# A third token buffer in the attention and Fourier stage of a fused attention and two-MLP kernel, with the mean and epsilon moved into the square root and GpSimd's product in four pieces

### Which function is being tuned?

```python
kv  = einsum('bhsd,bhse->bhde', k, v)
out = einsum('bhsd,bhde->bhse', q, kv)
x   = out / sqrt(mean(out * out, -1) + 1e-6) * g_norm      # heads side by side: (B, S, 512)

u   = x + real(fft(fft(x, axis=1), axis=2))
un  = (u - mean(u)) / sqrt(var(u) + 1e-6)
x2  = u + relu(un @ moe_w1) @ moe_w2

u2  = x2 + (x2^T @ U @ V)^T                                # token mixing, rank 32
out = u2 + relu(u2 @ moe2_w1) @ moe2_w2
```

### What was edited?

Batch b writes its tokens into one of three buffers (b % 3) where it had two, and its normalising waits for the store of batch b - 3. The multiplication of the sum of squares by 1/64 and the addition of epsilon move from a VectorE instruction into the scale and bias of ScalarE's square root. GpSimd's product with g_norm is issued as four instructions of 256 columns for each group where it was one of 1024. For the last batch, the unit of weight combinations is summed before the transform is added, and its two splits come earlier in the orders of ScalarE and VectorE. The mixing's second product reads all 128 rows of its operands. Semaphores for the stores are counted by buffer, and later readers of the memory wait for the new ones.

```diff
@@ buffers @@
-    x_sb = at("x_sb", a0, [PT, 2, 2 * NT, D])
+    x_sb = [at(f"x_sb{r}", a0 + 12288 * r, [PT, 2 * NT, D]) for r in range(2)]
+    x_sb.append(at("x_sb2", a0 + 81248 + 30720 + 12288, [PT, 2 * NT, D]))
-    ms_sb = at("ms_sb", a0 + 79808, [PT, 2, 2 * H])
+    eps_sb = at("eps_sb", a0 + 79808, [PT, 1])
@@ SyncE, store_u @@
-                    sp.dma_start(u_batch[b, :, g, :], x_sb[:, b % 2, 2 * g:2 * g + 2, :]).then_inc(
-                        last_stored if b == B - 1 else u_stored[g], 16)
+                    sp.dma_start(u_batch[b, :, g, :], x_sb[b % 3][:, 2 * g:2 * g + 2, :]).then_inc(u_stored[b % 3], 16)
@@ TensorE, mix @@
-                nc.tensor.matmul(ps[:, :], vp_lo[0:64, u, :], gt_sb[0:64, P, :], start=False, stop=True).then_inc(mix_done, 1)
+                nc.tensor.matmul(ps[:, :], vp_lo[:, u, :], gt_sb[:, P, :], start=False, stop=True).then_inc(mix_done, 1)
@@ ScalarE @@
             def root(b, g):
-                act.wait_ge(meaned, NT * b + g + 1)
-                nc.scalar.activation(rms_sb[:, g % 2, :], ms_sb[:, g % 2, :], ACT.Sqrt).then_inc(rooted, 1)
+                act.wait_ge(summed, NT * b + g + 1)
+                nc.scalar.activation(rms_sb[:, g % 2, :], ss_sb[:, g % 2, :], ACT.Sqrt, bias=eps_sb[:, :],
+                                     scale=1.0 / HD).then_inc(rooted, 1)
@@ ScalarE, after the last step @@
             deviation(0)
+            split_unit_hi(UNITS[7])
...
-            split_unit_hi(UNITS[7])
             copy_seq(B - 1, (0, 1))
@@ VectorE @@
             def sums(b, g):
...
-                dve.wait_ge(summed, NT * b + g + 1)
-                nc.vector.tensor_scalar(ms_sb[:, g % 2, :], ss_sb[:, g % 2, :], 1.0 / HD, EPS, ALU.mult, ALU.add).then_inc(meaned, 1)
-
-            def normalise(b, g, stored):
+
+            def normalise(b, g):
...
-                if stored:
-                    dve.wait_ge(u_stored[g], 16 * (b - 1))
+                if b >= 3 and g == 0:
+                    dve.wait_ge(u_stored[b % 3], 16 * NT * (b // 3))
@@ VectorE, end of phase1_step; the split stood after statistics(1) @@
                 split_unit_lo(UNITS[b - 1])
+                if not more:
+                    split_unit_lo(UNITS[b])
@@ GpSimd @@
             def weigh(b, g):
...
-                x = x_sb[:, b % 2, 2 * g:2 * g + 2, :].rearrange("p m (h e) -> p (m h) e", h=H)
-                nc.gpsimd.tensor_tensor(x, x, gn_sb[:, :].unsqueeze(1).to_broadcast([PT, 2 * H, HD]),
-                                        ALU.mult).then_inc(x_ready, 1)
+
+                for m in range(2):
+                    for n in range(2):
+                        x = x_sb[b % 3][:, 2 * g + m, 256 * n:256 * (n + 1)].rearrange("p (h e) -> p h e", h=H // 2)
+                        last = nc.gpsimd.tensor_tensor(x, x, gn_sb[:, :].unsqueeze(1).to_broadcast([PT, H // 2, HD]), ALU.mult)
+                last.then_inc(x_ready, 1)
...
+                if b == B - 1:
+                    sum_unit(UNITS[b])
                 for t in range(NT):
                     add_transform(b - 1, t)
-                sum_unit(UNITS[b])
+                if b < B - 1:
+                    sum_unit(UNITS[b])
```

More of the change, by code:

```diff
@@ L304, in build_program @@
         kv_summed, kv_copied = sem("kv_summed"), sem("kv_copied")
-        att_done, squared, summed, meaned = sem("att_done"), sem("squared"), sem("summed"), sem("meaned")
+        att_done, squared, summed, eps_set = sem("att_done"), sem("squared"), sem("summed"), sem("eps_set")
         rooted, inverted, scaled, x_ready = sem("rooted"), sem("inverted"), sem("scaled"), sem("x_ready")
@@ L309, in build_program @@
         sin_done, ds_ready, row_fixed = sem("sin_done"), sem("ds_ready"), sem("row_fixed")
-        u_added, u_stored = sem("u_added"), [sem(f"u_stored{g}") for g in range(NT)]
-        last_stored = sem("last_stored")
+        u_added, u_stored = sem("u_added"), [sem(f"u_stored{r}") for r in range(3)]
         step = sem("step")
@@ L458, in load_in @@
                 if q < NCH:
-                    for i in range(NT):
-                        sp.wait_ge(u_stored[i], 16 * 2)
+                    sp.wait_ge(u_stored[0], 16 * NT)
+                    sp.wait_ge(u_stored[1], 16 * NT)
                 elif g < NS:
-                    for i in range(NT):
-                        sp.wait_ge(u_stored[i], 16 * (B - 1))
-                    sp.wait_ge(last_stored, 16 * NT)
+                    for i in range(3):
+                        sp.wait_ge(u_stored[i], 16 * NT * len(range(i, B, 3)))
                 else:
@@ L548, in load_res @@
                     sp.wait_ge(in_turned, NCH)
+                else:
+                    sp.wait_ge(u_stored[2], 16 * NT * 2)
                 sp.dma_start(res_sb[j][:, :], u_tile[2 * g + j // CH, :, j % CH, :]).then_inc(res_loaded[j], 16)
@@ L1010, in _ @@
             copy_kv(0, first=True)
+            act.wait_ge(eps_set, 1)
             square(0, 0, True)
@@ L1079, in read @@
                     elif k == 0:
-                        for i in range(NT):
-                            act.wait_ge(u_stored[i], 16 * (B - 1))
+                        act.wait_ge(u_stored[0], 16 * NT * 3)
                     nc.scalar.activation(h_block("22", k), both(M1_PAIR[k]), ACT.Copy).then_inc(act_read, 1)
@@ L1094, in read @@
                     elif k == 0:
-                        act.wait_ge(last_stored, 16 * NT)
+                        act.wait_ge(u_stored[1], 16 * NT * 3)
                     nc.scalar.activation(h_block("12", k), both(S_PAIR[k]), ACT.Relu).then_inc(act_read, 1)
@@ L1197, in _ @@
             nc.vector.memset(warm_sb[:, :], 0.0).then_inc(warm_zeroed, 1)
+            nc.vector.memset(eps_sb[:, :], EPS).then_inc(eps_set, 1)
             nc.vector.memset(kv_sb[:, :, :], 0.0).then_inc(kv_zeroed, 1)
@@ L1210, in normalise @@
                 dve.wait_ge(inverted, NT * b + g + 1)
-                if stored:
-                    dve.wait_ge(u_stored[g], 16 * (b - 1))
+                if b >= 3 and g == 0:
+                    dve.wait_ge(u_stored[b % 3], 16 * NT * (b // 3))
                 for m in range(2):
                     nc.vector.tensor_tensor(
-                        x_sb[:, b % 2, 2 * g + m, :].rearrange("p (h e) -> p h e", h=H),
+                        x_sb[b % 3][:, 2 * g + m, :].rearrange("p (h e) -> p h e", h=H),
                         att_ps[2 * (g % 2) + m][0:PT, :].rearrange("p (h e) -> p h e", h=H),
@@ L1223, in fold @@
                     dve.wait_ge(folded, NT * b + g)
-                nc.vector.tensor_tensor(eo_sb[:, 0, :], x_sb[:, b % 2, 2 * g, :], x_sb[:, b % 2, 2 * g + 1, :],
+                nc.vector.tensor_tensor(eo_sb[:, 0, :], x_sb[b % 3][:, 2 * g, :], x_sb[b % 3][:, 2 * g + 1, :],
                                         ALU.add).then_inc(eo_ready, 1)
-                nc.vector.tensor_tensor(eo_sb[:, 1, :], x_sb[:, b % 2, 2 * g, :], x_sb[:, b % 2, 2 * g + 1, :],
+                nc.vector.tensor_tensor(eo_sb[:, 1, :], x_sb[b % 3][:, 2 * g, :], x_sb[b % 3][:, 2 * g + 1, :],
                                         ALU.subtract).then_inc(eo_ready, 1)
@@ L1234, in fold @@
                 if g == 0:
-                    nc.vector.tensor_copy(mrow_sb[:, b % 2, :], x_sb[0:1, b % 2, 1, :])
+                    nc.vector.tensor_copy(mrow_sb[:, b % 2, :], x_sb[b % 3][0:1, 1, :])
                     nc.vector.tensor_tensor(ce_sb[PT:PT + 1, 0, 1:256], O[0:1, 1:256], O[0:1, 511:256:-1], ALU.add)
@@ L1250, in fix_row @@
                 dve.wait_ge(u_added, NT * b + 1)
-                mirr = x_sb[0:1, b % 2, 1, :]
+                mirr = x_sb[b % 3][0:1, 1, :]
                 nc.vector.tensor_tensor(mirr[:, 0:LC], mrow_sb[:, b % 2, 0:LC], nyq_sb[:, :], ALU.add)
@@ L1271, in phase1_step @@
                 sums(b, 1)
-                normalise(b, 0, not first)
-                normalise(b, 1, not first)
+                normalise(b, 0)
+                normalise(b, 1)
                 fold(b, 0, False)
                 sums(b, 2)
-                normalise(b, 2, not first)
+                normalise(b, 2)
                 fold(b, 1, False)
@@ L1285, in phase1_step @@
                 split_unit_lo(UNITS[b - 1])
+                if not more:
+                    split_unit_lo(UNITS[b])
             sums(0, 0)
-            normalise(0, 0, False)
+            normalise(0, 0)
             sums(0, 1)
-            normalise(0, 1, False)
+            normalise(0, 1)
             fold(0, 0, True)
             sums(0, 2)
-            normalise(0, 2, False)
+            normalise(0, 2)
             fold(0, 1, True)
@@ L1422, in _ @@
             statistics(1)
-            split_unit_lo(UNITS[7])
             layer_norm(1)
@@ L1505, in weigh @@
                 pool.wait_ge(scaled, 2 * (NT * b + g + 1))
-                x = x_sb[:, b % 2, 2 * g:2 * g + 2, :].rearrange("p m (h e) -> p (m h) e", h=H)
-                nc.gpsimd.tensor_tensor(x, x, gn_sb[:, :].unsqueeze(1).to_broadcast([PT, 2 * H, HD]),
```

(5 more changed lines are left out.)

### What does the profiler show before the change?

How to read it: one execution, slowest core, us unless ns; L and a number is a source line. 1 busy time by engine, 2 the same in 40 slices (tenths; PEclk the granted TensorE clock), 3 DMA queues, 4 the chain that set the end, 5 groups by cost and what they waited for, 6 DMA issues and landing times.

```text
span 1914.1 us, 25807 instructions
## 1 busy us (share of the span) xinstructions
PE 1772.9 (93%) x9908; PEld 1687.3 (88%) x9908; DVE 1403.3 (73%) x1582; ACT 781.9 (41%) x1126; POOL 574.5 (30%) x356
## 2 busy tenths in 40 slices
PE   6887666998999999999999999799999999999998
PEld 5766555988999999999999999789999999999998
DVE  4888685799787786787776767975855946757657
ACT  1322223454354444544444445344334334434342
POOL 1657556235123032131220123530320401302303
PEclk8899787999999999999999999999999999999999
DMA  7465527699777788688786678785666666756663
GB/s 245 140 211 176 196 88 269 236 338 338 275 280 281 260 291 287 247 286 289 265 291 231 231 250 295 267 317 216 246 235 232 245 226 241 252 211 226 247 242 121
DMA packets 123819, 470.04 MB, mean 246 GB/s; under 512 B 12273, under 2 KB 49649, under 8 KB 84018
## 3 DMA queue, kind: packets, MB, share of 16 engines
q1 hardware_dynamic: 123698, 468.39, 69.3%
HBM read 389.70 MB, written 78.64 MB: 245 GB/s over the span
## 4 chain that ended last, share of the span: by engine, by line
PE 70%; DVE 15%; DMA 5%; issue 4%; POOL 2%; SPq 2%; ACT 1%; DVEq 0%; POOLq 0%; ACTq 0%
PE pair L838 11%; PE pair L840 11%; PE pair L839 11%; PE pair L855 11%; PE pair L857 10%; PE pair L856 10%; DVE t_lo L1330 3%; DVE t_raw L1349 3%; PE tr_ps L722 2%; DVE eo_sb L1226 2%; DMA u_dram<-x_sb 2%; DMA wc<-pb 2%; DMA in_sb<-x_dram 1%; DMA q_sb<-q_t 1%; POOL x_sb L1507 1%
## 5 line engine op out<-in xcount | busy, mean ns | idle before, releaser
L855 PE MATMUL pair<-t_hi,w_sb 128*128 128x384 f32 x1344 | 461.9, 344 | 31.7 <-DVE t_lo L1330 31.6
L838 PE MATMUL pair<-t_hi,w_sb 128*128 128x384 f32 x1344 | 464.5, 346 | 14.1 <-ACT h_sb L1082 8.2
L857 PE MATMUL pair<-t_hi,w_sb 128*128 128x384 f32 x1344 | 457.1, 340 | 0.0
L856 PE MATMUL pair<-t_lo,w_sb 128*128 128x384 f32 x1344 | 457.0, 340 | 0.0
L839 PE MATMUL pair<-t_lo,w_sb 128*128 128x384 f32 x1344 | 456.2, 339 | 0.0
L840 PE MATMUL pair<-t_hi,w_sb 128*128 128x384 f32 x1344 | 456.0, 339 | 0.0
L1330 DVE TENSOR_TENSOR t_lo<-t_raw,t_hi 128x768 fp32r<-128x768 f32 x300 | 353.2, 1184 | 13.4 <-ACT t_hi L1056 12.4
L1071 ACT ACTIVATE t_hi<-t_raw 128x768 fp32r<-128x768 f32 x240 | 202.4, 846 | 314.6 <-DVE t_raw L1349 235.8
L1552 POOL TENSOR_TENSOR t_raw<-h_sb 128x768 f32<-128x768 f32 x60 | 147.2, 2454 | 593.8 <-PE pair L857 593.8
L855 PEld LDWEIGHTS pair<-t_hi,w_sb 128*128 128x128 f32 x1344 | 253.5, 189 | 41.5 <-DVE t_lo L1330 40.2
L838 PEld LDWEIGHTS pair<-t_hi,w_sb 128*128 128x128 f32 x1344 | 252.9, 188 | 27.3 <-issue 23.8
(11 more groups left out here) (149 smaller groups left out, 2144.9 us busy)
## 6 DMA issues: line engine op xcount, KB each, us to landing
w_sb<-wc SPq DMA_DIRECT2D x260, 1024.0 KB, 4.9
wc<-w_sb SPq DMA_DIRECT2D x28, 1024.0 KB, 5.5
w_raw<-wr1a SPq DMA_DIRECT2D x24, 512.0 KB, 4.6
w_raw<-wr1b SPq DMA_DIRECT2D x24, 512.0 KB, 4.1
wc<-pb SPq DMA_DIRECT2D x16, 640.0 KB, 4.1
w_raw<-wr2a SPq DMA_DIRECT2D x10, 1024.0 KB, 6.4
wc<-pb_v SPq DMA_DIRECT2D x16, 640.0 KB, 5.0
w_raw<-wr2b SPq DMA_DIRECT2D x10, 1024.0 KB, 5.9
```

The lines of the kernel that those rows point to most:

```text
L838: nc.tensor.matmul(ps, w_hi, hi[:, x, :], start=(fresh and x == 0), stop=False, skip_group_check=True)
L855: nc.tensor.matmul(ps, w_hi, hi[:, f, :], start=(fresh and k == 0 and f == 0), stop=False, skip_group_check=True)
L856: nc.tensor.matmul(ps, w_hi, lo[:, f, :], start=False, stop=False, skip_group_check=True)
L857: last = nc.tensor.matmul(ps, w_lo, hi[:, f, :], start=False, stop=(k == 3 and f == 1), skip_group_check=True)
```

### How fast was the old version?

| what | us |
|---|---|
| median of the runs | 1918.45 |
| the profiled execution: its own time | 1916.0 |
| its span in the profile | 1914.1 |
| TensorE / VectorE / ScalarE / GpSimd busy over the span | 1772.9 / 1403.3 / 781.9 / 574.5 |
| one step of the first stage, from 123.93 to 158.90 us | 34.97 |
| TensorE / VectorE / ScalarE / GpSimd busy in that step | 26.95 / 28.28 / 9.84 / 21.91 |
| granted TensorE clock in that step, share of full speed | 0.89 |
| first product of the MLP stages starts | 331 |

### What did the forecast say?

A batch's 34.97 us step was bound by no engine's work, with VectorE waiting for u's store. Six steps give 35 us, the two first 2, the end 7: 44 us less, 1874 us, between 1859 and 1891.

### Faster or slower?

Change in run time: -2.5%.

The kernel takes 1871.68 us (median of four runs, 1869.39 to 1872.26) against 1918.43 us before, a ratio of 0.9745 (95% interval 0.9728 to 0.9763): 49 us less by the ratio, 46.7 by the medians. The profiled execution after spans 1869.9 us, 44.2 less than the one before.

What follows compares the result with a forecast made beforehand.

Steps and rivals of the forecast that it cites:

- The sum of 44 us: Whole kernel: 35 us from six steps, 2 from the two first steps, 7 at the stage's end, nothing from the mixing.
- the third buffer: First stage, VectorE's normalising: the wait for the store of u of b - 2 goes, winning 4.2 us a step.
- GpSimd comes next: First stage: GpSimd's product with g_norm can start at 156.0 at the earliest, against 160.2 before, limiting the gain to 4.2 us a step.
- The step's length: First stage, one batch: 5.8 us less than 34.97 us, a step of about 29 us, above TensorE's 27.
- the four pieces: GpSimd's product with g_norm, issued in four: shortens VectorE's fold by 1.3 us a step, since pieces still alternate with VectorE.
- The mean in the root: Mean moved off VectorE: costs 1.07 us on average, long cases lie under the wait that goes; adds some 0.3 us a step.
- The end of the stage: Last batch: TensorE's transform waits for ScalarE, which waits for GpSimd's late unit; earlier unit gives 7 of some 10 us.
- the same columns: nothing: The mixing's product: it has the same columns as before, so the change there gains nothing.
- The strongest way to end slower: First stage: pieces and folds lengthen each other, loads of q, k, v collide, steps keep their length: 1928 us; slower 0.02.

### Why was the prediction right in its sum and wrong in several terms?

The forecast was 1874 us (1859 to 1891); 1871.68 was measured. The sum of 44 us held partly by luck, because errors of opposite sign met in it. By the marks in the two traces, 36.6 us were won up to the first MLP product, where the forecast had all 44, and 12.2 us at the mixing, where it had nothing; 4.6 us in between went the other way.

- **The main cause, as forecast: the third buffer.** VectorE stood 35.0 us over the first stage, waiting for the store of the batch two steps back, which the queue issued only behind another store. With the buffer alone added to the kernel before, the time fell to 1891.65 us (ratio 0.9845, 0.983 to 0.986): 29.8 of the 49 us. The idle time ahead of the normalising fell from 35.5 to 0.7 us.
- **That GpSimd comes next: right.** Its product with g_norm follows its own last sum of the unit at once (at 116.9 us in the trace after), and VectorE now stands 32.0 us ahead of the fold, waiting for it. So not all of the wait was won. The forecast had 37 us for the steps up to the last batch's product (5.8 us in each of six, and 2 for the first two), and 31.2 were measured.
- **The step's length: 29 us forecast, 30.34 measured.** An ordinary step of 34.97 us became 4.6 us shorter, and not 5.8; the buffer alone made it 4.7 shorter, where the forecast had 4.2 for that part. One step before was longer than the others, 40.1 us, since the queue had also loaded tokens for the MLP stage ahead of the store; it alone gave 9.7 us, which the forecast by a mean step hadn't seen and which hid a part of the shortfall.
- **The term that was too large is the four pieces, 1.3 us a step; they gave nothing.** With the product put back into one instruction the kernel took 1870.74 us, the same as with four. The forecast took it that pieces would alternate with VectorE. In the second group of a step they did (the fold's difference took 1.21 us instead of 2.84), in the first not at all: the fold's sum stood through all four pieces, 3.25 us against 2.83 before. GpSimd pays for it, with 2.75 us for four pieces against 2.33 in one, both on the chain that sets the step, and with 3.97 against 2.66 for the third group, which the chain doesn't pass. Both outcomes come from the same code, so it seems to hang on when they meet: with the mean and epsilon back on VectorE, the first fold got in after one piece in two of five steps (1.20 us), and these took 29.9 us against 30.5. The Trainium skill, "SBUF — State Buffer", section "Who interferes with whom", says that a `tensor_tensor` of VectorE with both inputs in SBUF contends with GpSimd's reads; the trace agrees: the fold, with both inputs in SBUF, takes 0.68 us at one place and 2.83 at another, while the normalising, with one input in PSUM, takes 682 ns on average both before and after.
- **The mean in the root: small, as forecast** (0.3 us a step, 2 us in all). Put back, it cost 2.5 us, which the intervals don't tell from nothing.
- **The end of the stage: right, a little less than forecast.** 7 us were forecast for the last unit's earlier sum and splits. With these put back the kernel took 1877.18 us, 6 us more; the two intervals touch, but the traces say the same: from the last batch's product with g_norm to the first MLP product 62.5 us against 56.8, and 62.3 before. ScalarE's split at 267.64 then stood again between GpSimd's sums and TensorE's transform at 269.26.
- **TensorE's clock took a part of that gain back.** Before, the transform's last products came behind 7.2 us of idle time of TensorE, and six of them took 3.26 us, at a granted clock of 0.53 of full speed from 301.84 to 307.73 us, near the lower level of 1.2 GHz. After, they took 1.63 us at 1.00 (2.4 GHz), but they no longer stand on the chain of waits, so that this saves nothing by itself. The products on the chain behind them took 6.02 us after, at 0.72, where they took 4.27 at 1.00 before. With the buffer alone they took 7.84 us at 0.52.
- **The mixing: "the same columns: nothing" was wrong by 12 us.** This is the step that failed outright. With nothing but the mixing's second product over 128 rows instead of 64, the kernel before took 1907.52 us (ratio 0.9935, 0.9914 to 0.9956), 12.5 us less. The columns are the same, but with 64 rows between 128-row products the weights were loaded 0.31 us late and no longer under the product ahead (11.2 us over 36), the product took 0.50 us instead of 0.40, and the weight load of the product behind it was 0.24 us late: from the first mixing product to the second MLP product behind it 1.03 us against 0.63. 36 times 0.40 is 14.4 us, of which 12.2 show from the first mixing to the end. With 96 rows the saving was the same (1909.87 us; 676.1 us from the first to the last, against 676.0 with 128 rows and 687.9 with 64). The forecast priced the product by its columns and didn't look at its row in the trace, where the idle time stood. The Trainium skill, "TensorEngine Tiling (Array Packing)", section "Key Properties", says that changing the tiling mode drains the TensorE; the trace fits it, with late weight loads at and behind the 64-row product, and with none at 96 rows. That a mode changes here is an inference: the profile doesn't show it, and a weight load that merely isn't taken ahead of the running product would leave the same rows.
- **What the forecast hadn't:** between the first MLP product and the first mixing, the profiled execution after took 4.6 us longer (700.5 us against 695.9). The runs speak against its being the change's doing. Three kernels that do there what the kernel before does (the first with other waits for stores) took as long as the kernel after: 699.7 us with the buffer alone, 699.4 with the mixing over 128 rows alone, 701.2 over 96. So it is the profiled execution before that was short there, and as a whole it took 1916.0 us beside a median of 1918.4. Why this stretch varies stays open.

The single parts, by their ratios: buffer 29.8, mixing 12.5, the stage's end 6, the mean 2.5, the pieces nothing; together 51, against 49 for the whole. The first two were added to the kernel before and the others taken from the kernel after, so the sum need not close exactly. The strongest way to end slower, 1928 us with pieces and folds lengthening each other until the steps kept their length, didn't come, but half of it is in the trace: they do lengthen each other. Its price wasn't worked out either: 1 us for each of the 24 groups would be 24 us, not 10.

### What carries over to other kernels?

When a wait for a buffer goes, the step shrinks to the next chain, here the one that starts with GpSimd's product; read how much earlier that engine can start, and take that as the gain, step by step, since one long step can carry as much as two others. Cutting an instruction of the engine that sets the step, to let another engine in, gained nothing here. A small operand that uses 64 of TensorE's 128 rows amid full products deserves a look at the idle time ahead of its weight load: filling the rows was one line and a quarter of the gain.

### What did the runs show of the hardware?

- A product with 64 rows and 512 columns, between products with 128 rows at full clock, cost 0.40 us more than one with 128 rows, with its weight load 0.31 us late and the next one 0.24 us; one with 96 rows cost nothing more (395 ns each, no weight load late).
- Four GpSimd instructions back to back can hold off VectorE's sum of two SBUF operands for all four (3.25 us against 0.68 for an instruction of the same shape right behind them), and in another place of the same step let it in (1.21 us).
- Behind 7.2 us of idle time TensorE ran twelve products at a granted clock of 0.53 (5.9 us), and the 42 behind them at 1.00 (4.27 us before); the same 42 took 7.84 us at 0.52 in the kernel with the buffer alone.
